# Row turns moved from TensorE to DMA transposes, the first product two tiles ahead, and attention loads in four buffers

**Profile.** The page is one execution under the profiler, slowest core; times in us unless marked ns, Lnnn a source line. Parts: engine busy times, 40 slices in busy tenths (PEclk is TensorE's granted clock), DMA queues, the critical chain, the costliest instruction groups (busy, mean ns, idle before and its releaser), DMA issues.

```text
span 1249.0 us, 22781 instructions
## 1 busy us (share of the span) xinstructions
PE 1209.7 (97%) x7291; PEld 1018.2 (82%) x7292; DVE 339.9 (27%) x519; ACT 355.1 (28%) x487; POOL 326.3 (26%) x329
## 2 busy tenths in 40 slices
PE   7997899999999999999999999979999999999998
PEld 7986878888888888888888888778888888888887
DVE  5777821111111111111111111134441314232120
ACT  2434143243332332433323333312111111111111
POOL 4332254034251340431423405233030201110000
PEclk9999799999999999999999999999999999999999
DMA  8997236133232241331523314332120111110001
GB/s 272 313 317 254 70 119 208 42 109 109 76 120 74 85 133 34 109 117 34 146 81 109 109 43 118 93 110 61 43 67 35 51 51 34 60 36 18 24 1 68
DMA packets 44468, 123.35 MB, mean 99 GB/s; under 512 B 5808, under 2 KB 5936, under 8 KB 44400
## 3 DMA queue, kind: packets, MB, share of 16 engines
q1 hardware_dynamic: 28512, 80.10, 19.8%
q0 software_dynamic: 8240, 27.01, 8.0%
q10 hardware_dynamic: 7680, 15.73, 3.3%
HBM read 96.34 MB, written 28.31 MB: 100 GB/s over the span
## 4 chain that ended last, share of the span: by engine, by line
PE 90%; DVE 3%; DMA 3%; issue 1%; POOL 1%; SPq 1%; ACT 1%; POOLq 0%; ACTq 0%; DVEq 0%
PE A_ps L1067 8%; PE A_ps L1068 8%; PE A_ps L1069 8%; PE Y_ps L1067 8%; PE H_ps L1067 8%; PE Y_ps L1069 8%; PE H_ps L1069 8%; PE Y_ps L1068 8%; PE H_ps L1068 8%; PE HT_ps L1101 4%; DMA kS<-kW 3%; PE XG_ps L1076 2%; PE C_ps L1069 1%; PE X_ps L1069 1%; PE C_ps L1068 1%; PE X_ps L1068 1%
## 5 line engine op out<-in xcount | busy, mean ns | idle before, releaser
L390 POOL TENSOR_TENSOR wL<-raw,wH 128x1024 f32 (+1 forms) x68 | 162.2, 2406 | 242.6 <-ACT wH L576 239.3
L863 DVE TENSOR_TENSOR hTL<-HT_ps,hTH 128x1024 fp32r<-128x1024 f32 x55 | 67.4, 1225 | 562.6 <-ACT hTH L560 562.6
L1067 PE MATMUL A_ps<-x2TH,wH 128*128 128x512 f32 (+1 forms) x456 | 176.4, 387 | 1.4 <-DVE x2TL L897 1.4
L1069 PE MATMUL A_ps<-x2TH,wL 128*128 128x512 f32 (+1 forms) x456 | 174.4, 382 | 0.0
L1068 PE MATMUL A_ps<-x2TL,wH 128*128 128x512 f32 (+1 forms) x456 | 174.4, 382 | 0.0
L1067 PE MATMUL H_ps<-wH,xTH 128*128 (+1 forms) x424 | 171.5, 404 | 0.4 <-issue 0.4
L1067 PE MATMUL Y_ps<-wH,hTH 128*128 (+1 forms) x424 | 167.8, 396 | 2.6 <-DVE hTL L863 2.6
L1069 PE MATMUL Y_ps<-wH,hTL 128*128 (+1 forms) x424 | 166.8, 393 | 0.0
L1069 PE MATMUL H_ps<-wH,xTL 128*128 (+1 forms) x424 | 166.2, 392 | 0.0
L1068 PE MATMUL Y_ps<-wL,hTH 128*128 (+1 forms) x424 | 165.1, 389 | 0.0
L1068 PE MATMUL H_ps<-wL,xTH 128*128 (+1 forms) x424 | 164.8, 389 | 0.0
(11 more groups left out here) (183 smaller groups left out, 1457.9 us busy)
## 6 DMA issues: line engine op xcount, KB each, us to landing
raw<-weights SPq DMA_DIRECT2D x76, 512.0 KB, 3.5
y_rows<-ys ACTq DMA_DIRECT2D x53, 256.0 KB, 2.7
vS<-vW SPq DMA_DIRECT2D x24, 520.0 KB, 5.1
kS<-kW SPq DMA_DIRECT2D x24, 344.0 KB, 4.7
qs<-qT SPq DMA_DIRECT2D x24, 256.0 KB, 3.7
x_rows<-xa SPq DMA_DIRECT2D x24, 256.0 KB, 4.5
out<-raw SPq DMA_DIRECT2D x24, 256.0 KB, 2.0
y_rows<-x_rows ACTq DMA_DIRECT2D x1, 1792.0 KB, 8.3
```

Of the source, the lines that this page charges most:

```text
L390: pool.tensor_tensor(wL[:, bass.ds(at, CH)], raw[j][:], wH[:, bass.ds(at, CH)].bitcast(F32), ALU.subtract).then_inc(w_split, 1)
L863: dve.tensor_tensor(hTL[:], HT_ps[:], hTH[:].bitcast(F32), ALU.subtract).then_inc(hTL_ready, 1)
L1067: mm(out_, xH, wH_, start=first, stop=False)
L1069: return mm(out_, xL, wH_, start=False, stop=last)
```

**Timings so far.**

- median of 3 runs: 1249.18 us (1248.2 to 1250.06)
- profiled execution: 1250.7 us, its span 1249.0 us
- TensorE matmul busy: 1209.7 us (97%)
- VectorE, ScalarE, GpSimd busy: 339.9, 355.1, 326.3 us
- DMA queues: 123.35 MB, mean 99 GB/s
- granted TensorE clock, mean: 0.989
- chain that ended last: PE 90%, DVE 3%, DMA 3%

**Task.**

```python
for c in range(nc):                                   # attention: chunks of 32 queries, 64 dims, 8 heads
    q_c, k_ctx = q[:, :, c0:c0+32], k[:, :, c0-16:c0+32+8]     # cut at the ends
    k_full = np.concatenate([mem_k, k_ctx], axis=2)            # 8 memory keys ahead; v alike
    a = softmax(scale * q_c @ k_full.T)
    out[:, :, c0:c0+32] = a @ v_full
x = out as rows                                       # 3072 tokens x 512
logits = x @ w_gate + log1p(exp(x @ w_noise)) * noise # top 2 of 8 experts, softmax of the two
for e in range(8):
    h = np.maximum(x[mask] @ w1[e], 0.0)              # 512 -> 1024
    out[mask] += weight * (h @ w2[e])                 # 1024 -> 512
h = np.maximum(np.maximum(x @ w1, x @ w2), x @ w3)    # 512 -> 768
return h @ w_out                                      # 768 -> 512, float32
```

**Modification.** The attention loads: q and v get four buffers each. k is loaded once for each batch of six tiles into one of two large buffers, in pieces, in place of one overlapping window for each tile. The loops of this stage are unrolled.

x as stored: ScalarE writes each tile of x to DRAM as two planes of 16-bit halves (all low halves of a row, then all high halves). The gathered rows, 128x1024 16-bit values, are turned by a DMA transpose that SyncE issues; VectorE joins the planes back to 32-bit values in `xc`.

h: the rows of the first product are copied from PSUM as two planes, the first half of the columns by ScalarE and the second half by VectorE. A DMA transpose of SyncE turns the 128x2048 16-bit values, VectorE joins them in `hc`, ScalarE applies the relu while it makes the high part, and VectorE makes the low part. The high and low parts of h get two buffers. TensorE's twelve transposes for each tile are gone, and its order is `up` of tile t+2, then `down` of tile t. The weight pieces of the expert stage are issued by GpSimd behind its own split in place of SyncE.

```diff
-            def xg_t(t, r, j, first=False):
-                ...
-                for k in range(DK):
-                    last = tr(XG_ps[:, k, :], xg[j][:, k * P:(k + 1) * P], ident[:])
-            def h_t(t, first=False):
-                ...
-                for k in range(FK):
-                    last = tr(HT_ps[:, k, :], hs[:, k * P:(k + 1) * P], ident[:])
...
             with pe.Fori(0, (SURE - 4) // 2) as i:
                 for j in range(2):
                     t = 2 * i + 2 + j
-                    h_t(t)
-                    xg_t(t + 2, i + 2, j)
-                    up(t + 1, (1 + j) % 2)
+                    up(t + 2, j)
                     down(t, j)
...
+            def transpose_x(t, r, j, first=False):
+                sp.wait_ge(xg_landed[j], 16 * (r + 1))
+                ...
+                    sp.wait_ge(x_joined, t - 1)
+                sp.dma_start_transpose(out=xTp[j][:], in_=xg[j][:]).then_inc(xT_landed[j], 16)
+
+            def transpose_h(t, first=False):
+                sp.wait_ge(h_first, t + 1)
+                sp.wait_ge(h_second, t + 1)
+                ...
+                    sp.wait_ge(h_joined, t)
+                sp.dma_start_transpose(out=hTp[:], in_=hp[:]).then_inc(hT_landed, 16)
...
+            with sp.Fori(0, (T - 3) // 2) as i:
                 for j in range(2):
-                    load_w(2 * i + 2 + j, i + 1, j)
+                    transpose_x(2 * i + 3 + j, i + 1 + j, 1 - j)
+                    transpose_h(2 * i + 1 + j)
...
+            def first_planes(t):
+                act.wait_ge(l1_half, t + 1)
+                act.wait_ge(hT_landed, 16 * t)
+                act.copy(hp3[:, :, 0:F // 2], H_bits[:, :, 0:F // 2]).then_inc(h_first, 1)
...
+            def second_planes(t, first=False):
+                dve.wait_ge(l1_done, t + 1)
+                ...
+                    dve.wait_ge(hT_landed, 16 * t)
+                dve.tensor_copy(hp3[:, :, F // 2:F], H_bits[:, :, F // 2:F]).then_inc(h_second, 1)
+
+            def h_join(t, first=False):
+                dve.wait_ge(hT_landed, 16 * (t + 1))
+                ...
+                dve.tensor_copy(hc[:].bitcast(U16).rearrange("p k (c two) -> p two k c", two=2),
+                                hTp[:].rearrange("p (two k) c -> p two k c", two=2)).then_inc(h_joined, 1)
...
             def low_part(n, j, at):
                 ...
+                pool.dma_start(raw[j][:], weights[bass.ds(n + 2, 1)].rearrange("o p c -> (o p) c")
+                               ).then_inc(w_landed[j], 16)
...
-            def load_kq(u, j, first=False):
-                if not first:
-                    sp.wait_ge(scores, u - 1)
+            def load_q(u):
+                if u >= NB:
+                    sp.wait_ge(q_spread, 2 * (u - NB) + 2)
+                ...
+            def load_k(b, half):
+                if b >= 2:
+                    sp.wait_ge(scores, NT * (b - 1))
```

More of the change, by code:

```diff
@@ L27 @@
 CPT = P // CHUNK
-KW = (CPT - 1) * STEP + KEYS
+NT = S // P
+KL = (NT * CPT - 1) * STEP + KEYS
+KT = [0] + [(i * CPT - 1) * STEP + KEYS for i in (1, 3, NT)]
+NB = 4
 U = N // P
@@ L69, in ps @@
             return scope.enter_context(nc.psum_tensor(name, shape, F32))
+        sc = ExitStack()
+        sb("under_high_slot_0", [P, W], F32, sc)
+        kB = [sb(f"kB{i}", [P, HP, KL], F32, sc) for i in range(2)]
+        sb("under_low_slot_0", [P, 2 * W - 2 * HP * KL], F32, sc)
+        vS = [sb(f"vS{i}", [P, HP, 2, 2, VC], F32, sc) for i in range(NB)]
+        qs = [sb(f"qs{i}", [P, HP, CPT, CHUNK], F32, sc) for i in range(NB)]
+        xp = [sb(f"xp{i}", [P, 2, D], U16, sc) for i in range(2)]
+        sc.close()
+        sc = ExitStack()
+        sb("under_slots", [P, RING + W], F32, sc)
+        cmpT = [sb(f"cmpT{i}", [P, T + 2, NE], F32, sc) for i in range(3)]
+        et = sb("et", [P, T + 2], F32, sc)
+        et_i = sb("et_i", [P, T], I32, sc)
+        sc.close()
         wH = sb("wH", [P, RING], F32R)
@@ L129, in build @@
         onehot_t = sb("onehot_t", [P, T, TOPK * U], F16, sc)
[L130 to L136, removed]
         sc.close()
         sc = ExitStack()
[L140 removed]
+        xg = [sb(f"xg{i}", [P, 2 * D], U16, sc) for i in range(2)]
         xTH = [sb(f"xTH{i}", [P, DK, P], F32R, sc) for i in range(2)]
         xTL = [sb(f"xTL{i}", [P, DK, P], F32R, sc) for i in range(2)]
[L143 to L145 removed]
+        hp = sb("hp", [P, 2 * F], U16, sc)
+        hTp = sb("hTp", [P, 2 * FK, P], U16, sc)
+        hc = sb("hc", [P, FK, P], F32, sc)
         ys = [sb(f"ys{i}", [P, D], F32, sc) for i in range(2)]
@@ L149, in build @@
         g_more = [sb(f"g_more{i}", [P, D], F32, sc) for i in range(4)]
+        hTH = [sb(f"hTH{i}", [P, FK, P], F32R, sc) for i in range(2)]
+        hTL = [sb(f"hTL{i}", [P, FK, P], F32R, sc) for i in range(2)]
+        xTp = [sb(f"xTp{i}", [P, 2 * DK, P], U16, sc) for i in range(2)]
+        xc = sb("xc", [P, DK, P], F32, sc)
         sc.close()
@@ L197, in build @@
         O4 = O_ps[:, :, 0:HP * VC].rearrange("p b (h v) -> p b h v", v=VC)
+        hp3 = hp[:].rearrange("p (two c) -> p two c", two=2)
+        H_bits = H_ps[:].bitcast(U16).rearrange("p (c two) -> p two c", two=2)
         LOG = G_ps[:, 0:U * 2 * NE].rearrange("p (u c) -> p c u", c=2 * NE)
@@ L204, in build @@
         const_dve = sem("const_dve")
-        ld_kq = [sem(f"ld_kq{i}") for i in range(2)]
-        ld_v = [sem(f"ld_v{i}") for i in range(2)]
+        ld_q = [sem(f"ld_q{i}") for i in range(NB)]
+        ld_k_first = [sem(f"ld_k_first{i}") for i in range(3)]
+        ld_k = [sem(f"ld_k{i}") for i in range(2)]
+        ld_v = [sem(f"ld_v{i}") for i in range(NB)]
         q_spread = sem("q_spread")
@@ L238, in build @@
         w_landed = [sem(f"w_landed{i}") for i in range(2)]
+        w_first = [sem(f"w_first{i}") for i in range(2)]
+        w_last = [sem(f"w_last{i}") for i in range(2)]
         w_high = sem("w_high")
@@ L244, in build @@
         xg_landed = [sem(f"xg_landed{i}") for i in range(2)]
-        xg_T = sem("xg_T")
+        x_planes = sem("x_planes")
+        xT_landed = [sem(f"xT_landed{i}") for i in range(2)]
+        x_joined = sem("x_joined")
+        sp_waited = sem("sp_waited")
         xTH_ready = sem("xTH_ready")
@@ new lines, in load_k_first @@
+            def load_k_first(piece):
+                at = slice(KT[piece], KT[piece + 1])
+                sp.dma_start(kB[0][:, :, at], kW[0, :, :, at]).then_inc(ld_k_first[piece], 16)
+            def load_k(b, half):
+                if b >= 2:
+                    sp.wait_ge(scores, NT * (b - 1))
+                at = slice(half * HP // 2, (half + 1) * HP // 2)
+                sp.dma_start(kB[b % 2][:, at], kW[b, :, at]).then_inc(ld_k[b % 2], 16)
+            def store_x(u, j):
+                sp.wait_ge(x_planes, u + 1)
+                sp.dma_start(x_dram[bass.ds(u * P, P), :], xp[j][:].rearrange("p two c -> p (two c)")).then_inc(x_stored[j], 16)
@@ L299, in _ @@
+            load_q(0)
+            load_k_first(0)
+            load_q(1)
+            load_v(0)
+            load_k_first(1)
+            load_v(1)
             sp.dma_start(wg[:], wgn).then_inc(ld_const, 16)
+            load_q(2)
+            load_v(2)
+            load_k_first(2)
             sp.dma_start(noise_s, noise).then_inc(ld_const, 16)
[L301 to L314, removed]
+            for u in range(U):
+                if u + 3 < U:
+                    load_q(u + 3)
+                    load_v(u + 3)
+                if u % NT in (1, 2) and u // NT + 1 < B:
+                    load_k(u // NT + 1, u % NT - 1)
+                if 1 <= u < U - 2:
+                    store_x(u - 1, (u - 1) % 2)
@@ L315, in load_w, with load_first @@
+            def load_first(n):
+                if n >= 2:
                     sp.wait_ge(w_split, n - 1)
-                sp.dma_start(raw[j][:], weights[bass.ds(n, 1)].rearrange("o p c -> (o p) c")).then_inc(w_landed[j], 16)
-            load_w(0, 0, 0, True)
-            load_w(1, 0, 1, True)
+                sp.dma_start(raw[n % 2][:], weights[n]).then_inc(w_first[n % 2], 16)
+            load_first(0)
+            load_first(1)
             for u in range(U - 3, U):
                 store_x(u, u % 2)
-            with sp.Fori(0, NCH // 2 - 1) as i:
-                for j in range(2):
-                    load_w(2 * i + 2 + j, i + 1, j)
+            for n in range(2, EC // 2 + 2):
+                load_first(n)
@@ new lines, in _ @@
+            transpose_x(0, 0, 0, True)
+            transpose_x(1, 0, 1, True)
+            transpose_x(2, 1, 0)
+            transpose_h(0, True)
+            with sp.Fori(0, (T - 3) // 2) as i:
+                for j in range(2):
+                    transpose_x(2 * i + 3 + j, i + 1 + j, 1 - j)
+                    transpose_h(2 * i + 1 + j)
+            for t in range(T - 2, T):
+                transpose_h(t)
+            for n in range(POOL_CH + 2, NCH):
+                sp.wait_ge(w_split, n - 1)
```

(193 more changed lines are left out.)

215 lines of the change are left out of this document (115 added, 100 removed).

**After the run.** New time over old: 0.9565, so faster.

The kernel after took 1195.51 us (median of 4 runs, 1192.53 to 1198.74) against 1249.41 us before on the same chips, a ratio of 0.9565 with a 95% interval of 0.9548 to 0.9583: faster by 54 us. The profiled execution took 1196.69 us, its span is 1195.1 us.

A forecast was written before the change was run, and what follows sets the result against it. The prediction took TensorE to bound the expert stage. From 1249 us it took 69 for transposes and 5 for attention buffers, then added 3 and 2 for the first and last tiles: 1180 us, range 1163 to 1225.

The forecast's parts named there:

- 53 tiles x 1.31 us = 69 us: Expert stage: taking the transposes of h and x off TensorE saves 1.31 us a tile, 69 us over 53 tiles.
- 8 us a tile for x and h: Expert stage: both DMA transposes through one queue take 8 us a tile if they move like plain copies.
- 4 to 5 us more: Expert stage, VectorE: two joins and a copy add 4 to 5 us a tile on top of 2, which fits.
- The danger that the forecast named: Expert stage: DMA transposes at half pace take 16 us a tile, adding 196 us, near 1440 us; chance of slower 0.18.
- two down and one up: Expert stage, `up` two tiles ahead: a tile's h has about 16 us before its own `down`.
- an estimate of 10: Expert stage, way of h between its products: 4 us of transfer and 6 us of copies.
- 3 us for the first tile's x: Expert stage start: a DMA transpose and a join between gather and product add about 3 us.
- 2 us for the last tile's h: Expert stage end: the last tile's h comes back later, adding about 2 us.
- 5 us to deeper buffers: Attention: deeper buffers take back about 5 us of the 6.4 us of waits for spread q; PE holds the rest.

The follow-up runs named there:

- VectorE's order alone: Kernel after, with VectorE copying its half of the first tile's h before joining the third tile's x; ScalarE's weight pieces not moved: 1195.02 us.

**Why the prediction was right, and where its sum was short.**

**The main cause.** The kernel is faster because TensorE, which is busy all through the expert stage, no longer turns rows: a tile went from 12.32 us to 10.97, and with twelve transposes a tile put back on TensorE and everything else left as changed, the kernel took 1260.7 us, 65 us more, with a tile of 12.31 us. (In the profiled executions 59 us of the rise lie in the expert stage; the rest lies in stages that were not changed.) The forecast priced the gain as 53 tiles x 1.31 us = 69 us from the two transpose steps in the chain, and in the middle of the stage that held.

**The DMA way fits.** The forecast took a DMA transpose to move like a plain copy, 8 us a tile for x and h within the 11.0 us of a tile. They landed after medians of 3.4 and 4.8 us, 8.2 together, and TensorE did not wait between about 180 and 740 us. VectorE's busy time went from 1.8 to 6.7 us a tile, as forecast (4 to 5 us more). The Trainium skill's page "Advanced Engine Details and Errata", section "X-Bar Transpose (TRN2)", says that transposes by DMA are as fast as regular DMAs; the trace agrees roughly, with 4.8 us for 512 KB turned beside 4.5 us for a plain weight piece of that size in the same kernel, and 3.5 us before the change. The Trainium skill's page "VectorE: DVE Perf Modes", section "The three transpose paths", gives 1309 ns for one 128x128 block of two-byte values by DMA. As a rate this would make h's sixteen blocks 21 us, by an estimate from that page; the trace does not bear it out as one, with 4.8 us for the sixteen. The danger that the forecast named, transposes too slow for the tile, was not far off: with h turned twice the DMA share rose from 0.74 to 0.95 and the kernel took 1305.3 us. There VectorE waited 406.6 us for turned h, and its low part of x, which it makes behind that wait, kept TensorE for 74.7 us.

**The distance.** The forecast said that h has about 16 us, "two down and one up", before its own second product. It is two of each: after `up` of a tile come `down`, `up`, `down`, `up`, some 22 us. The way itself was sized well: copy to planes 1.2, transpose 4.8, join 1.3, relu 1.1, low part 1.2, together 9.6 us against an estimate of 10.

**The step that was mis-sized: the ends of the pipeline.** The sum had 3 us for the first tile's x and 2 us for the last tile's h. The way of x cost 1.8 us (table of tokens to first matmul 11.3 us before, 13.1 after), less than forecast, and the wait for the last h itself was 1.7 us. What the sum left out is that at both ends TensorE waits for other steps of the new way. At 158 to 164 us it was idle for 5.4 us, until VectorE had copied the first h out of PSUM, which the next first product needs empty; VectorE had first waited for the third tile's x. At 172 to 176 us it was idle for 3.9 us, for a low part of x that VectorE makes behind its join of the first h. At 743 us it was idle for 8.4 us, until ScalarE had copied an h, behind a weight piece that took 13.6 us to land and beside a transpose of h that took 14.9. These four idle stretches sum to 19.4 us, where the kernel before has 4.1 us in the stage. Behind them the granted clock was 0.50 to 0.57, so that products ran at 1.2 GHz in place of 2.4; the last tile's second product took 8.5 us (754.0 to 762.5), against 5.5 at the full clock and 7.3 in the kernel before. Of the 69 us, 20 were so given back: about 15 by the idle time, which leaves some 5 for the clock, by subtraction. The expert stage shortened by 49.1 us, and this is the main part of why the time was 1195.5 us and not 1180.

**What set the ends was only partly the order of the program.** With VectorE's and ScalarE's copies of the first h moved ahead of work that waits for other transfers, the start of the stage was 6.5 us shorter, and the kernel took 1198.0 us, no less. In the profiled execution of that kernel one transpose of h landed after 20.4 us amid four other transfers and TensorE lost 10.0 us later on. The Trainium skill's page "DMA: Bandwidth & Descriptors", section "Issuing engines are not separate DMA queues", says that transfers from all issuing engines run on the same 16 DMA engines and interleave; the trace agrees: a transpose of SyncE was late while the bytes came from GpSimd's and ScalarE's queues. What decides in which execution this happens stays open.

**Attention: the size was near, the reason was wrong.** The forecast gave 5 us to deeper buffers; the stage and the routing behind it ended 7.2 us earlier. Part of that is chance: in the profiled executions of the four other kernels that have this attention code unchanged they ended at 139.5, 140.0, 142.1 and 144.1 us, so the gain is between 2.7 and 7.3 us. And with two buffers for q and v and the old order of loads, the rest of the change left in, they ended 25 us later than before the change (171.6 against 146.8 us; the kernel took 1218.3 us). So the rest of the change costs time here that the forecast put at nothing, and the four buffers with their earlier loads are worth 32 us, of which 25 pay for it. The trace points to the planes: SyncE waited 72.7 us at the store of x for ScalarE's copy into planes, with the next loads behind it in its program, and TensorE's clock fell to 0.81 from 40 to 80 us. That this is the cause was not shown, as neither the planes nor the new loads of k were taken out alone.

**What to carry to other kernels.**

Work taken off an engine that is busy all the time came back one for one in the middle of the stage (1.35 us a tile for 1.31 us of transposes), but not in the total; price the substitute by its length and by what share of the shared engines it takes, and check both against the length of one tile. A longer way from product to product cost nothing here in the middle of the pipeline and 20 us at its ends: list there, engine by engine, what stands ahead of each step of the way, and count idle time and half-clock time. The four runs after spread over 6.2 us, the four of before over 1.9; that this comes from transfers that are late in one execution and not in another is likely from the traces, but not shown.

**What the runs showed of the hardware.**

- The granted clock was 0.50 in the 4 us behind an idle stretch of 5.4 us (164 to 168 us) and 0.51 from 752 to 760 us behind one of 8.4 us; it was 1.00 in every window between 200 and 720 us, in which TensorE was always busy.
- The kernel with the DMA transposes moves 178,048 packets under 512 bytes (292,448 with h turned twice) where the kernel before had 5,808, and still a 512 KB transpose landed in 4.3 us at best.
- From 740 to 744 us the DMA engines showed a share of 1.30 at only 65 GB/s, while a weight piece issued at 734.6 us landed 13.6 us later and a transpose of h after 14.9 us. In the kernel with both orders of the start changed it was 1.14 at 123 GB/s from 216 to 220 us, as the transpose that took 20.4 us was in flight. So a full share at a low rate went with both of the longest stalls.
- One VectorE instruction on 128x24 values took 2.12 us at 160.0 us, while GpSimd's split of a weight piece ran from 159.8 to 162.1; with VectorE's order alone changed the same instruction took 0.18 us at 167.8. The joins of h took 1.35 us at the median and 3.98 at most. The cause was not tried.
